# Attention, a dense feed-forward layer and a routed expert layer on one core: SyncE instead of GpSimd takes the last waits

**Profiler page.** The page is one execution under the profiler, slowest core; times in us unless marked ns, Lnnn a source line. Parts: engine busy times, 40 slices in busy tenths (PEclk is TensorE's granted clock), DMA queues, the critical chain, the costliest instruction groups (busy, mean ns, idle before and its releaser), DMA issues.

```text
span 685.0 us, 13197 instructions
## 1 busy us (share of the span) xinstructions
PE 664.5 (97%) x4577; PEld 563.4 (82%) x4578; DVE 379.1 (55%) x1358; ACT 355.7 (52%) x1025; POOL 147.0 (21%) x176
## 2 busy tenths in 40 slices
PE   8999999999999999999999999999999999999993
PEld 4578888888888889989889899898887888887872
DVE  3867865555455534334344243344657797677951
ACT  4877866655655533333333333333446685656740
POOL 3456511231223102001001010010022542223411
PEclk9999999999999999999999999999999999999997
DMA  6557734324421250200201102001244887686920
GB/s 211 188 156 251 255 118 165 96 75 114 146 76 41 80 171 1 93 1 4 90 1 34 58 0 92 0 0 68 87 108 146 255 295 239 194 266 196 299 72 14
DMA packets 45154, 81.52 MB, mean 119 GB/s; under 512 B 6595, under 2 KB 10691, under 8 KB 45089
## 3 DMA queue, kind: packets, MB, share of 16 engines
q1 hardware_dynamic: 41360, 75.01, 34.2%
q0 software_dynamic: 3184, 4.64, 2.2%
q10 hardware_dynamic: 544, 1.05, 0.4%
HBM read 65.06 MB, written 17.47 MB: 120 GB/s over the span
## 4 chain that ended last, share of the span: by engine, by line
PE 90%; DVE 3%; POOL 2%; issue 2%; ACT 2%; DVEq 0%; POOLq 0%
PE ph L1451 28%; PE px L1464 28%; PE py L1589 7%; PE pe_h L1552 6%; PE pscore L1401 3%; PE py L1593 3%; PE pe_h L1556 3%; PE ptrans L1410 3%; PE pctx L1423 2%; PE px L1659 1%; PE phT L1572 1%; POOL probs L706 1%; PE ph L1475 1%; PE pxT L1529 1%; PE ph L1481 1%
## 5 line engine op out<-in xcount | busy, mean ns | idle before, releaser
L1451 PE MATMUL ph<-x_hi,w_hi 128*128 128x256 f32 x576 | 166.0, 288 | 0.4 <-DVE x_lo L1092 0.4
L1189 DVE SCALAR_TENSOR_TENSOR gated<-gated,ph 128x256 f32<-128x256 f32 x144 | 60.6, 421 | 185.7 <-ACT gated L920 185.7
L1451 PE MATMUL ph<-x_lo,w_hi 128*128 128x256 f32 x576 | 160.4, 279 | 0.0
L1451 PE MATMUL ph<-x_hi,w_lo 128*128 128x256 f32 x576 | 160.3, 278 | 0.0
L1464 PE MATMUL px<-w_hi,g_hi 128*128 128x512 f32 x288 | 117.7, 409 | 0.0
L1451 PEld LDWEIGHTS ph<-x_hi,w_hi 128*128 128x128 f32 x576 | 108.2, 188 | 7.6 <-issue 3.3
L1464 PE MATMUL px<-w_hi,g_lo 128*128 128x512 f32 x288 | 113.6, 394 | 0.0
L1464 PE MATMUL px<-w_lo,g_hi 128*128 128x512 f32 x288 | 113.0, 392 | 0.0
L1451 PEld LDWEIGHTS ph<-x_lo,w_hi 128*128 128x128 f32 x576 | 108.7, 189 | 3.6
L1451 PEld LDWEIGHTS ph<-x_hi,w_lo 128*128 128x128 f32 x576 | 108.6, 188 | 0.0
L920 ACT ACTIVATE gated<-ph 128x256 f32<-128x256 f32 x144 | 54.9, 382 | 100.0 <-PE ph L1451 100.0
(11 more groups left out here) (218 smaller groups left out, 1038.7 us busy)
## 6 DMA issues: line engine op xcount, KB each, us to landing
w_raw<-we SPq DMA_DIRECT2D x64, 256.0 KB, 3.6
more_raw<-we SPq DMA_DIRECT2D x64, 256.0 KB, 4.3
w_raw<-wf SPq DMA_DIRECT2D x32, 256.0 KB, 3.7
vs<-vw SPq DMA_DIRECT2D x16, 384.0 KB, 3.1
qs<-qT SPq DMA_DIRECT2D x16, 288.0 KB, 3.9
ks<-kT SPq DMA_DIRECT2D x16, 288.0 KB, 4.7
xT_dram<-x_stage SPq DMA_DIRECT2D x16, 288.0 KB, 3.0
x_lo<-xT_dram SPq DMA_DIRECT2D x8, 512.0 KB, 4.1
```

Source lines behind the costliest of these rows:

```text
L1189: nc.vector.scalar_tensor_tensor(gated[s % 2][:, :], gated[s % 2][:, :], 1.0, ph[s % 2][:, 0:TT], ALU.add, ALU.mult).then_inc(gated_done, 1)
L1451: last = nc.tensor.matmul(ph[f % 2][:, 0:TT], up_w(w, k, f), x[p][:, k, :], start=(at == 0 and n == 0), stop=(at == KD - 1 and n == 2))
```

**Starting point.**

| what | value |
|---|---|
| median of 3 runs | 688.52 us (688.07 to 688.97) |
| the profiled execution's own time | 686.59 us |
| its span | 685.0 us |
| PE busy | 664.5 us (97%) |
| DVE, ACT busy | 379.1 us, 355.7 us |
| POOL busy | 147.0 us (21%) |
| weights loaded for experts (`w_raw<-we`, `more_raw<-we`) | 64 and 64 chunks, 16 to an expert |

**Reference program.**

```python
# attention: B=4, heads=8, S=576, head_dim=64, local mask in half of the heads, strided in the others
scores = np.where(masks, scale * np.matmul(q, k.transpose(0, 1, 3, 2)), -1e9)
x = softmax(scores) @ v                       # laid out as 2304 tokens x 512
# dense layer
h = x @ w_in                                  # 512 -> 2048
x = (h * (1.0 / (1.0 + np.exp(-1.702 * h)))) @ w_out
# routed layer: E=8 experts, F=1024
do_compute = x @ w_skip > 0
out = x.copy()
e_idx = np.argmax(xc @ w_gate, axis=1)        # xc: the rows with do_compute
for e in range(E):
    h = np.maximum(xc[e_idx == e] @ w1[e], 0.0)
    y[e_idx == e] = gate_w[e_idx == e, None] * (h @ w2[e])
out[do_compute] = xc + y
```

**Change tried.** Where `total > E` doesn't hold, eight waits (two parities of stored rows, gathers, gather lists and scatter lists) stood at the end of GpSimd's program. They are taken away there, and stand at the end of SyncE's program instead. The waits of the other branch, for more tiles, stay on GpSimd.

```diff
@@ sync
                 with sp.Fori(0, MAXT - E) as o:
                     with sp.If(total > o + E):
                         load_more(o + 1)
+            with sp.Else():
+                for p in range(2):
+                    sp.wait_ge(rows_stored[p], E // 2 * 16 * EH)
+                    sp.wait_ge(gathered[p], E // 2 * 16 * EH)
+                    sp.wait_ge(gather_slots_in[p], (E // 2 - 1) * 16)
+                    sp.wait_ge(scatter_slots_in[p], E // 2 * 16)
@@ gpsimd
                 pool.wait_ge(scatter_slots_in[0], ((total >> 1) + 1) * 16)
                 pool.wait_ge(scatter_slots_in[1], ((total + 1) >> 1) * 16)
-            with pool.Else():
-                for p in range(2):
-                    pool.wait_ge(rows_stored[p], E // 2 * 16 * EH)
-                    pool.wait_ge(gathered[p], E // 2 * 16 * EH)
-                    pool.wait_ge(gather_slots_in[p], (E // 2 - 1) * 16)
-                    pool.wait_ge(scatter_slots_in[p], E // 2 * 16)
```

**Estimate beforehand.** TensorE bounds the kernel almost to its end, but only GpSimd's queue sets the end; starting its DRAIN earlier gives 688.5 - 2.1 = 686.4 us, otherwise 688.0 us. The prediction was 686.6 us, range 685.8 to 688.5 us.

**After the run.** Run time stayed within half a per cent, down by 0.28%.

The kernel after the change took 686.81 us, the median of 19 runs, and the kernel before 688.56 us, the median of 19 runs beside them. The ratio is 0.9972, with a 95% interval of 0.9963 to 0.9982: 1.9 us less (1.2 to 2.5 us). The ratio isn't that of the two medians, which differ by 1.75 us. The spans of the two profiled executions don't show it (685.3 us after, 685.0 us before): the one taken before, at 686.59 us, was faster than any of those 19 (lowest 687.18 us). So the end of the span has to be measured by itself.

The account below looks back on a forecast made before the run.

Parts of the forecast that it names:

- The chain: End of the program: last scatter, its landing at about 678.7 us, waits until 679.0 us, then GpSimd's DRAIN from 679.2 us.
- from the free engine: GpSimd's DRAIN at the end: starts at 677.07 us instead of 679.2 us, saving 2.1 us, for 686.4 us; held somewhat likelier.
- from the landing: GpSimd's DRAIN at the end: its 5.55 us count from the last scatter's landing, so only 0.5 us goes, for 688.0 us.
- the waits' own passage: GpSimd's queue between the last scatter's landing and the DRAIN's start: 679.2 - 678.7 = 0.5 us.
- work of its own: GpSimd's closing DRAIN: its 5.55 us are work that begins when the engine is free, at 677.07 us.

**Why the prediction was right.**

The prediction was 686.6 us, a gain of 2.1 us by shifting the start of GpSimd's DRAIN. The measured time was 686.81 us, 1.9 us less than before (1.2 to 2.5 us).

**The cause.** Before the change, three things ran one behind the other at the end of the program: the last scatter, its landing with the waits for it on GpSimd's queue (2.1 us), and GpSimd's DRAIN (5.55 us). With the waits on SyncE, the DRAIN runs beside the landing. From VectorE's last write of 128 rows to the end of the span it took 11.66 us before and 9.56 us after. That is 2.10 us, or 0.30% of 688.6 us, inside the measured interval of 0.18% to 0.37%. The spans of the profiled executions hid it, since the one taken of the kernel after reached that write 2.4 us later. That delay isn't put down to the change: the kernel before with only GpSimd's DRAIN left out, which has the unchanged program on SyncE, reached it 1.9 us later too.

**The chain was read rightly.** The prediction said that nothing but GpSimd's queue sets the end, since the other engines' DRAINs are over 9 us or more before the end (VectorE's at 675.6 of 685.0 us). Leaving out GpSimd's DRAIN cut the tail from 9.56 to 5.98 us. It also said that SyncE would be out of its waits long before the DRAIN's end; SyncE was out 3.6 us ahead of it.

**The choice between two readings came out right, and was no more than a choice.** Either the DRAIN's 5.55 us run from the free engine, for 686.4 us, or from the landing, for 688.0 us. The prediction gave no row that tells them apart, held the first for somewhat likelier (0.58), and its range took in both. That the time fell on the first was partly luck; the traces after the change show that it is the true one. After the change the DRAIN ends 5.5 to 5.6 us after the engine is free, although the landing comes 1.5 us after that moment. With the wait for the landing alone put back on GpSimd, the DRAIN took 5.547 us from where it was entered, and the kernel 688.07 us. That wait is worth 1.72 us of the tail; the seven others, queued around it, are worth the remaining 0.38 us (the prediction had 0.5 us for the waits' own passage), and six of them put back without it cost nothing (tail 9.49 us, 686.86 us).

**What the waits' place is worth without the DRAIN.** With GpSimd's DRAIN left out of both kernels, the tails were 6.05 us with the waits on GpSimd and 5.98 us with them on SyncE. Here the change gains 0.07 us, no more than the 0.1 us to which two tails compare. It pays by overlap.

**What was not right is the picture behind it.** The reading that the forecast rests on called the DRAIN work of its own. A second DRAIN right behind the first took 0.05 us, and one ahead of any DMA of GpSimd's took 0.04 us. A DRAIN in front of the last tile's scatters, in 12 idle microseconds, shortened the last one from 5.55 to 1.44 us behind the free engine, and the kernel took 682.47 us. So it settles, once, something that GpSimd's DMAs leave behind. This didn't touch the forecast, since both kernels have the same DMAs behind their only DRAIN, but an early DRAIN took another 9.56 - 5.38 = 4.2 us off the tail, twice the change's gain (0.5 us of them because the last tile's first scatter started sooner, and the rest is the shorter DRAIN). What sets its price stays open: it doesn't go by the number of DMAs alone, of which six cost 5.0 us in one place and nine 1.5 us in another.

**The rest of the tail.** With a DRAIN ahead of the last tile's first scatter, and with its second one, which stores nothing, left out, the tail is 4.52 us and the kernel takes 681.29 us (ratio 0.9893, 0.9877 to 0.9910). The landing of the remaining scatter and SyncE's waits behind it set the end there.

**What to carry to other kernels.**

Look at what stands between the last operation and the end of the span, and on which queue: if GpSimd has issued DMAs, its closing DRAIN can be the last thing to finish, and then its queue should be given no open wait that another queue can take. Six waits that were long settled cost nothing there. A DRAIN put where GpSimd is idle anyway, shortly before its last DMAs, takes most of the price off the end. For a change worth 0.3%, compare the affected stretch and not the spans of single executions: here the rest of the kernel differed by more than the gain (2.4 us), and the faster kernel had the longer span (685.3 against 685.0 us).

**What the runs showed of the hardware.**

GpSimd's DRAIN at the end took 5.547 us to the nanosecond in two kernels whose queues entered it 2.1 and 1.85 us after the engine was free. And in the kernel after the change 12 idle microseconds ahead of the last two scatters left it at 5.55 us behind the free engine, where a DRAIN in that stretch left 1.44 us. So what it settles isn't settled by idle time; only a DRAIN did it. SyncE's took 13 ns after the change and 52 ns before it, and VectorE's 793 ns, the rest of its last write. The Trainium skill (page "VectorE: DVE Perf Modes", section "The DRAIN you can't avoid") tells of a boilerplate DRAIN of about 12 ns from a program's preamble and postamble, constant and on all five engines. SyncE's 13 ns are of that size, and SyncE's 52 ns and GpSimd's 5,547 ns are not; whether the DRAINs at the end of this kernel's block are among those that the page means, no run here shows.

The last scatter before the change stored nothing, all its 64 rows lying beyond the expert's tokens, and still took 2.6 us from issue to landing (the kernel that issues it only if there are such rows left it out and took 684.86 us). The Trainium skill (page "DMA: Bandwidth & Descriptors", section "Anatomy of one DMA — SWDGE (gpsimd) path") gives a fixed cost of about 2 us for a DMA from GpSimd, most of it completion. This landing, 0.6 us above that with nothing stored, agrees with it in that most of the time isn't the bytes'.

The last tile's first scatter waits for VectorE's write of 128 rows (0.75 us). It started 0.27 us behind the end of that write where a DRAIN or a read of a register stood on the queue in front of its wait (six kernels), and 0.78 us behind it otherwise (eight kernels, within 0.02 us). The cause wasn't isolated.
